# Down-projection of a two-layer feed-forward: from classical blocks to seven block products with turned output

### What is the reference?

```python
def _moe2_ref(x, w_in, w_out) -> np.ndarray:      # x 3072 x 512, w_in 512 x 2048, w_out 2048 x 512
    h = x @ w_in
    g = h * (1.0 / (1.0 + np.exp(-1.702 * h)))
    return (g @ w_out).astype(np.float32)

def reference(**kwargs):
    ...
    x = _moe_ref(x=x, **moe_kwargs)
    return _moe2_ref(x=x, **moe2_kwargs)
```

### What was edited?

The down-projection is also done with seven block products. A group's output is 2 blocks of 256 columns by 2 halves of 512 tokens; the hidden layer falls into an early and a late half of 8 blocks each. Weights are now stationary and 512 tokens of activations move, so that a bank holds 128 columns of the output, turned. A group has 7 products of 8 steps, each with 2 output blocks and 3 matmuls. GpSimd forms four of the activation operands in place (`sum_acts`) and takes over the sums of the next group's rows that VectorE made. Partial results are copied and added between banks and SBUF (`keep_block`, `add_block`), then turned by TensorE (`turn_out`) and copied to `f_out`. The last two of the eight turned blocks of a group are turned in the next group's first pair, or after the last step. The weight sums for `w_out` take eight more rounds on GpSimd among the expert tiles, each with a load and a store of `w_comb`. Weight pieces are 14 a group instead of 16, in rows of 256 columns.

```diff
@@ -90,16 +90,28 @@
 hi_at = lambda entry: entry * QUAD if entry < A21_AT else (entry - 1) * QUAD
 COMB_BUFS, HI_BUFS, ACT_BUFS, ROW_BUFS, FIRST_BUFS, MIX_BUFS = 3, 2, 3, 4, 6, 2
-OUT_PIECES = DM * FF // P // PIECE
-FPP = PIECE // DM
-GROUP_PIECES = PAIRS_F + 2 * OUT_PIECES
+COMBS = 2 * PAIRS_F
+ROUNDS = 4
+STEPS = PRODUCTS * PAIRS_F
+SPP = PIECE // QUAD
+OUT_PIECES = STEPS // SPP
+GROUP_PIECES = PAIRS_F + OUT_PIECES
+assert DM == 4 * P and PAIRS_F == 2 * SPP
 READY_TURNS = ((0, 1), (2, 3), (4, 5), (6, 7))
 TURN_AFTER = {(3, P3): (0, 1), (3, P7): (2, 3), (6, P3): (4, 5), (6, P7): (6, 7)}
-NEXT_X = {2: (P1, 0), 4: (P5, 1), 6: (P6, 1), 7: (P3, 3), 9: (P7, 0), 10: (P2, 2), 12: (P4, 1)}
-NEXT_MIX = {3: (1, 1, 1, 0), 5: (2, 1, 3, 1), 8: (3, 0, 1, 0), 11: (4, 1, 2, 1)}
-SPLITS = 2 * PAIRS_F + 2 * OUT_PIECES
+NEXT_X = {4: (P1, 0), 9: (P5, 1), 14: (P6, 1), 18: (P3, 3), 23: (P7, 0), 28: (P2, 2), 33: (P4, 1)}
+SPLITS = 2 * PAIRS_F + OUT_PIECES
+
+OPERAND = {P1: (0, 0), P5: (0, 1), P6: (0, 1), P3: (1, 1), P7: (0, 0), P2: (1, 0), P4: (0, 1)}
+SUM_OF = {P5: 0, P6: 1, P7: 2, P4: 3}
+KEEP_AT = {10: P1, 18: P5, 26: P6}
+ADD_AT = {34: P3, 42: P7, 50: P2}
+PLACED = (P3, P7, P2, P4)
+TURN_AT = {37: 0, 45: 1, 53: 2}
+PLACE_AT = {41: 0, 49: 1}
+PLACE_OF = {P3: (1, 0), P7: (1, 1), P2: (0, 0), P4: (0, 1)}
@@ -194,7 +214,7 @@
         y_slots = nc.dram_tensor("y_slots", [MAX_TILES * P, ROW], F32, kind="Internal").ap()
         y_head = nc.dram_tensor("y_head", [HEAD_TILES * P, ROW], F32, kind="Internal").ap()
         gate_rows = nc.dram_tensor("gate_rows", [N, 1], F32, kind="Internal").ap()
-        w_comb = nc.dram_tensor("w_comb", [PAIRS_F, P, COMB], F32, kind="Internal").ap()
+        w_comb = nc.dram_tensor("w_comb", [COMBS, P, COMB], F32, kind="Internal").ap()
         def keep(name, shape, dt):
@@ -397,8 +418,10 @@
                                             for i, n in enumerate((NE, EARLY, EARLY_COLS)))
         ps_gT, ps_hid, ps_hT, ps_y = quad(0), [banks[1], banks[2]], [quad(3), quad(4)], banks[5]
         ps_last = banks[6]
-        ps_fT, ps_out = [quad(6), quad(7)], banks[0:HT]
+        ps_fT = [quad(6), quad(7)]
         ps_X, ps_Y, ps_Z = [banks[0], banks[4]], [banks[1], banks[5]], [banks[2], banks[3]]
+        down_bank = {P1: ps_Z, P5: ps_Y, P6: ps_Z, P3: ps_Y, P7: ps_Z, P2: ps_X, P4: ps_Z}
+        ps_turned = [quad(6), quad(7)]
         ps_gate = banks[6][0:TILES, 0:P]
         ps_y_of = [banks[5], banks[6]]
...
+        def act_operand(m):
+
+            n, kk = divmod(m, PAIRS_F)
+            late, side = OPERAND[n]
+            return act_f[:, kk + PAIRS_F * late, side * HALF:(side + 1) * HALF]
@@ -571,13 +621,14 @@
                 if k < PAIRS_F:
                     sp.dma_start(comb_f[buf][:, :], w_comb[k]).then_inc(comb_in[buf], DMA_INC)
                 else:
-                    i = (k - PAIRS_F) % OUT_PIECES
-                    sp.dma_start(comb_f[buf][:, 0:PIECE].rearrange("p (c d) -> p c d", d=DM),
-                                 w_out[i * FPP * P:(i + 1) * FPP * P, :].rearrange("(c p) d -> p c d", p=P)).then_inc(
+                    product, half = divmod(k - PAIRS_F, 2)
+                    first, at_ = PAIRS_F + SPP * half, ENTRY[product] * QUAD
+                    sp.dma_start(comb_f[buf][:, 0:PIECE].rearrange("p (c d) -> p c d", d=QUAD),
+                                 w_comb[first:first + SPP, :, at_:at_ + QUAD].rearrange("c p d -> p c d")).then_inc(
                         comb_in[buf], DMA_INC)
@@ -776,11 +827,63 @@
                 dst = w_comb[bass.ds(r, 1), :, :].rearrange("a p f -> p (a f)")
                 pool.dma_start(dst, mix_in[:, buf, :]).then_inc(quads_stored[buf], DMA_INC)
+            def sum_acts(g):
+
+                a = lambda late, kk, side: act_f[:, kk + PAIRS_F * late, side * HALF:(side + 1) * HALF]
+                q = lambda i: xT4[:, i]
+                sub = lambda dst, x, y: nc.gpsimd.tensor_tensor(dst, x, y, ALU.subtract)
+                summed = len(SUM_OF) * PAIRS_F * g
+
+                def sum_p5(kk):
+                    pool.wait_ge(act_done, 4 * (PAIRS_F * g + kk) + 4)
+                    sub(a(0, kk, 1), a(0, kk, 1), a(0, kk, 0)).then_inc(act_summed, 1)
+
+                def sum_p6(kk):
+                    pool.wait_ge(act_split, STEPS * g + PAIRS_F * P5 + kk + 1)
+                    sub(a(0, kk, 1), a(1, kk, 1), a(0, kk, 1)).then_inc(act_summed, 1)
+
+                def sum_p7(kk):
+                    pool.wait_ge(act_summed, summed + PAIRS_F + kk + 1)
+                    sub(a(0, kk, 0), a(0, kk, 1), a(0, kk, 0)).then_inc(act_summed, 1)
+
+                def sum_p4(kk):
+                    pool.wait_ge(act_split, STEPS * g + PAIRS_F * P6 + kk + 1)
+                    pool.wait_ge(act_summed, summed + 2 * PAIRS_F + kk + 1)
+                    sub(a(0, kk, 1), a(1, kk, 0), a(0, kk, 1)).then_inc(act_summed, 1)
+
+                def mix_x(n, split, dst, x, y):
+                    if g + 1 == GROUPS:
+                        return
+                    if n == 0:
+                        pool.wait_ge(fT_copied, GT * (g + 2))
+                    else:
+                        pool.wait_ge(x_split, PRODUCTS * (g + 1) + split + 1)
+                        pool.wait_ge(x_mixed, 4 * (g + 1) + n)
+                    sub(q(dst), q(x), q(y)).then_inc(x_mixed, 1)
+
+                for kk in range(PAIRS_F):
+                    sum_p5(kk)
+                mix_x(0, None, 1, 1, 0)
+                for kk in range(SPP):
+                    sum_p6(kk)
+                mix_x(1, P5, 1, 3, 1)
+                for kk in range(SPP, PAIRS_F):
+                    sum_p6(kk)
+                mix_x(2, P1, 0, 1, 0)
+                for kk in range(SPP):
+                    sum_p7(kk)
+                mix_x(3, P6, 1, 2, 1)
+                for kk in range(SPP, PAIRS_F):
+                    sum_p7(kk)
+                for kk in range(PAIRS_F):
+                    sum_p4(kk)
+
             def store_half(g, p):
+                for m in range(2):
+                    hold(out_placed[m], 4 * g + (2 if p == 1 else 4))
                 for i in range(HT):
                     j = HT * p + i
-                    hold(out_copied[i % 2], HT * g + HT // 2 * p + (i // 2 + 1))
                     pool.indirect_dma_start(
                         out=out, out_offset=bass.IndirectOffsetOnAxis(ap=token_idx[:, g % 2, j:j + 1], axis=0),
@@ -788,17 +891,19 @@
             hold(place_ready, 1)
             for buf in range(MIX_BUFS):
                 load_quads(buf, buf)
+            per_buf = ROUNDS // MIX_BUFS
             with pool.Fori(0, HEAD_LOOPS) as it:
                 for j in range(XG_BUFS):
                     pool_step(it * XG_BUFS + (FIRST_LOOPED + j), (FIRST_LOOPED + j) % XG_BUFS)
-                    if 1 <= j <= MIX_BUFS:
-                        mix_quads(it * MIX_BUFS + (j - 1), j - 1, it + 1)
-                    if j > MIX_BUFS:
-                        buf = j - MIX_BUFS - 1
-                        hold(quads_stored[buf], DMA_INC * it + DMA_INC)
-                        load_quads(it * MIX_BUFS + (MIX_BUFS + buf), buf)
+                    if j < ROUNDS:
+                        mix_quads(it * ROUNDS + j, j % MIX_BUFS, it * per_buf + (j // MIX_BUFS + 1))
+                    if j > 0:
+                        buf, nth = (j - 1) % MIX_BUFS, (j - 1) // MIX_BUFS + 1
+                        hold(quads_stored[buf], DMA_INC * per_buf * it + DMA_INC * nth)
+                        load_quads(it * ROUNDS + (j - 1 + MIX_BUFS), buf)
+            done_rounds = HEAD_LOOPS * ROUNDS
             for buf in range(MIX_BUFS):
-                mix_quads(HEAD_LOOPS * MIX_BUFS + buf, buf, HEAD_LOOPS + 1)
+                mix_quads(done_rounds + buf, buf, HEAD_LOOPS * per_buf + 1)
@@ -806,6 +911,11 @@
             with pool.Fori(HEAD_LOOPS, READY_LOOPS) as it:
                 for j in range(XG_BUFS):
                     pool_step(it * XG_BUFS + (FIRST_LOOPED + j), (FIRST_LOOPED + j) % XG_BUFS)
+                    if j < MIX_BUFS:
+                        hold(quads_stored[j], DMA_INC * (HEAD_LOOPS * per_buf + 1))
+                        load_quads(done_rounds + MIX_BUFS + j, j)
+                    elif j < 2 * MIX_BUFS:
+                        mix_quads(done_rounds + j, j - MIX_BUFS, HEAD_LOOPS * per_buf + 2)
             fetch_first(range(FIRST_BUFS, GT))
             with pool.Fori(READY_LOOPS, TILE_LOOPS) as it:
@@ -1007,9 +1119,8 @@
                 sigmoid(act_f[:, k + PAIRS_F, 0:HALF], ps_X[k % 2][:, :])
             def split_act(g, m):
-                t = 2 * FFC * g + m
-                p, f = divmod(m, FFC)
-                wait(act, act_used, max(t - ACT_BUFS + 1, 0))
+                n, kk = divmod(m, PAIRS_F)
+                wait(act, act_used, max(STEPS * g + m - ACT_BUFS + 1, 0))
                 if m == 0:
                     act.wait_ge(act_done, 4 * PAIRS_F * g + 4 * (PAIRS_F - 2) + 4)
                     if g + 1 < GROUPS:
@@ -1017,16 +1128,28 @@
```

(197 more changed lines are left out.)

33 lines of the change are left out of this document (24 added, 9 removed).

### What does the profiler show before the change?

The page is one execution under the profiler, slowest core; times in us unless marked ns, Lnnn a source line. Parts: engine busy times, 40 slices in busy tenths (PEclk is TensorE's granted clock), DMA queues, the critical chain, the costliest instruction groups (busy, mean ns, idle before and its releaser), DMA issues.

```text
span 967.7 us, 16741 instructions
## 1 busy us (share of the span) xinstructions
PE 948.6 (98%) x5941; PEld 777.3 (80%) x5942; DVE 486.0 (50%) x759; ACT 410.0 (42%) x657; POOL 247.3 (26%) x279
## 2 busy tenths in 40 slices
PE   7999999999999999999999999999999999999997
PEld 5777877888888888888788888888888888888886
DVE  3487584222222222234756884555687545666453
ACT  2335522222222222233666654356665445565442
POOL 4435416655333765300120001032000200000011
PEclk8999998999999999999999999999999999999999
DMA  7778586656344657211452224464123444223342
GB/s 255 248 284 316 182 187 196 218 196 209 119 131 143 237 196 250 66 46 68 127 188 66 86 89 136 147 211 137 66 88 87 153 141 163 88 87 87 98 134 73
DMA packets 51721, 145.19 MB, mean 150 GB/s; under 512 B 6204, under 2 KB 6372, under 8 KB 47540
## 3 DMA queue, kind: packets, MB, share of 16 engines
q1 hardware_dynamic: 30160, 85.50, 27.5%
q0 software_dynamic: 11504, 40.74, 12.9%
q10 hardware_dynamic: 9972, 17.89, 5.2%
HBM read 100.81 MB, written 34.90 MB: 140 GB/s over the span
## 4 chain that ended last, share of the span: by engine, by line
PE 94%; DMA 2%; issue 1%; DVE 1%; ACT 1%; POOL 0%; SPq 0%; POOLq 0%; ACTq 0%; DVEq 0%
PE bank L1738 26%; PE bank L1740 26%; PE bank L1739 26%; PE bank L1777 2%; PE bank L1648 2%; PE bank L1622 2%; DMA qk_in<-qk 2%; PE bank L1657 1%; PE bank L1600 1%; PE bank L1638 1%; PE bank L1609 1%; PE bank L1857 1%; PE bank L1668 1%; PE bank L1682 1%; PE bank L1689 0%
## 5 line engine op out<-in xcount | busy, mean ns | idle before, releaser
L1740 PE MATMUL bank<-w_hi,act_lo 128*128 128x512 f32 x384 | 150.3, 391 | 0.0
L1738 PE MATMUL bank<-w_hi,act_hi 128*128 128x512 f32 x384 | 150.1, 391 | 0.0
L1739 PE MATMUL bank<-comb_lo,act_hi 128*128 128x512 f32 x384 | 150.0, 391 | 0.0
L1738 PE MATMUL bank<-mix_hi,w_hi 128*128 128x512 f32 x336 | 131.8, 392 | 1.7 <-ACT h_sum L835 0.8
L1740 PE MATMUL bank<-mix_hi,comb_lo 128*128 128x512 f32 x336 | 131.6, 392 | 0.0
L1739 PE MATMUL bank<-mix_lo,w_hi 128*128 128x512 f32 x336 | 131.0, 390 | 0.0
L835 ACT ACTIVATE w_hi<-comb 128x1024 fp32r<-128x1024 f32 x96 | 96.0, 1002 | 76.0 <-PE bank L1740 73.2
L784 POOL DMA_INDIRECT out<-f_out,token_idx x24 | 26.1, 1088 | 385.6 <-ACT f_out L835 303.2
L1162 DVE TENSOR_TENSOR hT_lo<-bank,hT_hi 128x512 fp32r<-128x512 f32 x52 | 35.8, 691 | 119.4 <-ACT hT_hi L835 119.4
L1497 DVE TENSOR_TENSOR comb_lo<-comb,w_hi 128x1024 fp32r<-128x1024 f32 x48 | 58.7, 1224 | 72.6 <-ACT w_hi L835 71.8
L1503 DVE TENSOR_TENSOR h_sum<-bank,h_sum 128x512 f32<-128x512 f32 x72 | 49.5, 689 | 78.9 <-PE bank L1740 78.7
(11 more groups left out here) (238 smaller groups left out, 1641.5 us busy)
## 6 DMA issues: line engine op xcount, KB each, us to landing
comb<-w_comb SPq DMA_DIRECT2D x24, 1024.0 KB, 5.1
comb<-w_out SPq DMA_DIRECT2D x48, 512.0 KB, 3.5
qk_in<-qk SPq DMA_DIRECT2D x24, 512.0 KB, 4.0
raw<-w SPq DMA_DIRECT2D x24, 512.0 KB, 6.3
weights<-raw POOLq DMA_DIRECT2D x16, 512.0 KB, 4.6
w_comb<-mix_in POOLq DMA_DIRECT2D x8, 1024.0 KB, 4.3
y_slots<-y_out ACTq DMA_DIRECT2D x26, 256.5 KB, 4.3
v_in<-v SPq DMA_DIRECT2D x24, 256.0 KB, 5.5
```

Source lines behind the costliest of these rows:

```text
L1738: mm(dst, hi, w_hi, start=first, stop=False, skip_group_check=skip)
L1739: mm(dst, hi, w_lo, start=False, stop=False, skip_group_check=skip)
L1740: return mm(dst, lo, w_hi, start=False, stop=last, skip_group_check=skip)
```

### How fast was the old version?

| | |
|---|---|
| time, median of 3 runs | 964.51 us (962.99 to 967.5) |
| span of the profiled execution | 967.7 us |
| TensorE busy in the span | 948.6 us (98%) |
| VectorE, ScalarE, GpSimd busy | 486.0 us (50%), 410.0 us (42%), 247.3 us (26%) |
| from 560 to 960 us: TensorE, VectorE, ScalarE, GpSimd busy | 400.0, 239.0, 208.4, 34.3 us; granted TensorE clock 1.00 |
| from 300 to 460 us (expert tiles): TensorE, GpSimd busy | 159.5, 65.3 us |
| matmuls of the down-projection | 3 lines x 384, mean 391 ns each, overlapping |
| split of weights 128x1024 | ScalarE 1002 ns, VectorE 1224 ns |
| GpSimd subtract of 128x1024 | 2411 ns (x16) |
| chain that ended last | 94% on TensorE |

### What was predicted before the run?

From the up-projection on, TensorE's instruction stream was taken as the bound. 964.5 - 33 (matmuls) + 12 (turns) + 3 (end) + 16 (operand waits) + 36 (exclusion) = 999 us, range 965 to 1025.

### What happened to the run time?

Slower: a run takes 10.3% more time than it did.

| | before | after |
|---|---|---|
| time, median | 966.0 us (962.99 to 970.65, 4 runs) | 1065.62 us (1060.64 to 1069.97, 4 runs) |
| ratio to before | 1 | 1.1026, 95% interval 1.099 to 1.1062 |
| span of the profiled execution | 967.7 us | 1067.6 us |

The kernel is 10% slower. First the page of the kernel after: busy time by engine, TensorE's busy tenths and granted clock in 40 slices, and the last chain of waits by engine and line.

What follows compares the result with a forecast made beforehand.

Steps and rivals of the forecast that it cites:

- Fewer matmuls, 33 us less: Down-projection on TensorE: 1008 matmuls in place of 1152, 144 fewer at 0.23 us each, 33 us saved.
- Turns, 12 us: Down-projection on TensorE: 96 added turns of 128x128, priced from 32 that took 4.1 us, 12 us added.
- Exclusion, 36 us: Steps 8 to 36 of each down stage: GpSimd and VectorE subtracts exclude each other; 15, 15 and 6 us charged.
- Weight remainders in the way of activation remainders, 16 us: Down stages, where a weight piece is split: the next activation remainder comes 0.4 us late, 39 times, 16 us.
- Doubled rounds, nothing: Expert tiles: the doubled weight rounds run on GpSimd, mostly idle there, so nothing was charged.
- The end, 3 us: After the last matmul: a copy, a turn, a copy and all four stores, 3 us added.
- The strongest way to the other side: Down stages: three-deep operand buffers absorb both waits, leaving fewer matmuls and added turns, 947 us; chance of faster 0.10.

### Why was the prediction wrong?

The direction was right, the size was not: 999 us with a range of 965 to 1025 was forecast, and 1065.6 us measured. The main cause of the slowdown is one that the prediction named and sized at about half: GpSimd and VectorE hold each other up on subtracts that read SBUF tiles. With GpSimd's activation sums cut to 8 of 512 columns the kernel took 1003.1 us, and with its sums of the next rows cut too 998.6, so that they cost 67 us, where 36 were charged. With fills in place of the activation sums, which write the same tiles and read none, it took 1010.1 us, and with all sums made by VectorE 1014.5: what costs is GpSimd's reading beside VectorE, not the making of the sums. The second step that failed is the waits for operands that TensorE has even without these sums: 16 us were charged, and the traces show about 40. The third is the doubled rounds of weight sums: nothing was charged, and they cost 11.

With the measured sizes the prediction's own sum closes: 966 - 33 (matmuls) + 10 (turns) + 5 (end) + 11 (rounds) + 40 (operand waits) + 67 (GpSimd's sums) = 1066 us. The 40 and the 5 are read from stage lengths in the traces, the others from runs.

Point by point:

- **Fewer matmuls, 33 us less: right as a term.** 144 matmuls at 0.23 us are gone. But it isn't a gain: with the sums cut to 8 columns and the weight remainder taken later, the down stages were still 90.6, 90.7 and 87.0 us against 87.9, 87.8 and 88.0. What the matmuls saved is spent on turns and on waits for operands.
- **Turns, 12 us: near.** Leaving out 72 of 96 took 7.3 us off, so 10 for all.
- **Exclusion, 36 us: the step that failed most.** The prediction counted, for steps 8 to 36 of a group's 56, some 34 us of VectorE work that reads two SBUF tiles, 24 GpSimd sums and four of rows (35 us by its prices), and 39 us of TensorE. It then supposed that a part would slide into later steps, and charged 15, 15 and 6 us. Laid end to end the two engines' work is 34 + 35 = 69 us, and 28 + 25 = 53 in the third group, which has no rows of a next group; the three stretches took 69.6, 69.0 and 54.7 us. So the sum without a discount was right for the length of the stretch, and nothing slid: steps 36 to 56 took the same 33.1 us with the sums in full and with 8 columns. Luck has a part in how close it comes. The price of 1.05 us for a GpSimd sum was read from an instruction that multiplies a tile by a few factors, and a sum of two tiles takes 1.29; but 23 and 3 fell into the stretch, not 24 and 4. And the excess over TensorE's 39 us, 30, 30 and 14 us, is near the measured cost of the sums (27, 25 and 14 us by the down stages) because two errors cancel: without the sums the stretch takes 46.8, 46.8 and 43.2 us and not 39, and 4.3, 2.5 and 2.6 us more are lost in the first eight steps. The row that the exclusion was read from, a VectorE subtract of 2.68 us in place of 1.23, was taken as held up by one GpSimd instruction; it stood behind two, of 1.29 and 1.05 us.
- **Weight remainders in the way of activation remainders, 16 us: right in kind, too small.** With all sums 8 columns wide the down stages took 94.2, 94.1 and 90.4 us to their last product, where 336 matmuls at 0.229 us (88.0 us for 384 before) and 24 turns at 0.10 make 79.4: 40 us over in all. TensorE's waits for this operand are 24.4 us of it, in 38 places; and a wait costs some 0.27 us beyond its length, since the two matmuls behind it start 0.39 and 0.34 us after the ones before them and not 0.23. Taking the weight remainder two steps later gave back 12.3 us (998.6 to 986.3). The prediction counted only the regular 0.4 us at each piece. It left out the steps where a split of the next group's rows, an addition or a copy stands beside the piece, for which waits of 0.8 to 1.5 us are in the trace.
- **Doubled rounds, nothing: wrong.** The kernel before with sixteen rounds took 976.5 us, 10.9 more. GpSimd had the time, as the prediction said. But the last round ends later, and the first copy of turned rows, into memory that the rounds use, waits for its store: 7.7 us of TensorE in one place. The average idleness of an engine says nothing of a deadline.
- **The end, 3 us: too low.** From the last product to the end it was 10.1 us against 4.9, so 5.2.
- **The lower clock** was not foreseen. It came with the gaps (0.90 in the first down stage against 1.00). With 58 us of extra matmuls in the gaps it rose to 0.97 and the kernel took 1070.9 us, not less. What it costs by itself isn't shown.

The strongest way to the other side, that the three-deep operand buffers would absorb the waits and leave 947 us, did not come about in part either: with the sums next to free it was 998.6 us.

What each step of mending gave, one after the other: activation sums cut to 8 columns 62.5 us, sums of rows 4.5, weight remainder later 12.3, three turns in four left out 7.3. That brings 1065.6 to 978.9, and the rounds are 10.9 of what is left above 965. So no version of this form was found that is faster. The best with the full output, all sums on VectorE in a better order, took 998.6 us.

The up stages, 6 us longer together, follow from the same causes. With the sums cut to 8 columns, replaced by fills or made by VectorE, the first is as long as before and the second and third 1.1 us longer each: they hold the last eight turns of the group before (0.4 us with one turn in four). The other 3 us are there only with GpSimd's activation sums in full, of which it makes the first seven or eight of a group during the up stage.

Left open: the waits that remain with narrow sums and the weight remainder moved. In the first down stage they stand at steps 1 and 2, 10, 15 and 16, 19 and 20, 24, 34 to 36, 42 to 44 and 50 to 52, that is, mostly right behind the splits of the next group's rows and the copies and additions of whole blocks. Moving those was not tried.

### What carries over to other kernels?

When a change takes work from the engine that sets the pace, recount the engines that feed it per step, not per kernel: here a step fell from 2.75 to 1.38 us while its operand kept its 0.6 us on ScalarE and 0.69 on VectorE, and one matmul in eight less gained nothing. Add VectorE's work on two SBUF tiles and GpSimd's reading work in the same stretch as if one engine did both. Where that sum is longer than TensorE's work, it is the length of the stretch (72, 72 and 57 us by the shortest times of each instruction, 69.6, 69.0 and 54.7 measured); where a step is long enough, as in the kernel before, the same collisions cost 5 us in a stage or nothing. Take the price of an instruction from one that reads the same operands. It can be cheaper to give VectorE the sums outright (51 us here). Before a queue of background work is lengthened, look for who waits for its last item.

### What did the runs show of the hardware?

- VectorE's subtract of two 128x512 SBUF tiles took 0.69 us alone and 1.07 us in the mean beside GpSimd's, and GpSimd's 1.83 us against 1.29; the same pair in the kernel before took 1.00 and 1.71 us. Where both had work in a row they took turns: three of VectorE's took 6.2 us from 597.5 us on, beside GpSimd's of 1.7 to 2.8 us each. With fills of the same tiles, which read nothing, VectorE's took 0.75 us in the mean.
- GpSimd's instruction on 128x512 took 1.29 us where it read two whole tiles and 1.05 where it multiplied one by a few factors.
- A wait of 2.1 us, after ones of 2.2 and 2.9 us in the 11 us before, was followed by matmuls 0.42 us apart, the lower clock level, until 603.3 us.
- Extra matmuls in such gaps were nearly free: 252 of them added 5 us.
